# Gate matrix turned on chip, the value rows fetched earlier, and work moved between VectorE, ScalarE and GpSimd

**Profile.** The page is one execution under the profiler, slowest core; times in us unless marked ns, Lnnn a source line. Parts: engine busy times, 40 slices in busy tenths (PEclk is TensorE's granted clock), DMA queues, the critical chain, the costliest instruction groups (busy, mean ns, idle before and its releaser), DMA issues.

```text
span 968.4 us, 21612 instructions
## 1 busy us (share of the span) xinstructions
PE 877.0 (91%) x7340; PEld 788.8 (81%) x7340; DVE 653.4 (67%) x1509; ACT 449.2 (46%) x1132; POOL 374.7 (39%) x449
## 2 busy tenths in 40 slices
PE   7799753898899998999898999999999999999996
PEld 6688653787799787799787799788888999999994
DVE  6577322678667677677578677533778877777775
ACT  4345221454455463454464464543335544555555
POOL 2351210375585574585475585652110011100001
PEclk9999885999999998999899999999999999999999
DMA  8544895223233322323322324115156111621211
GB/s 237 155 148 127 4 102 190 68 83 88 91 86 89 101 84 88 100 78 100 101 72 88 99 78 120 57 55 183 58 154 218 43 43 54 217 62 48 52 45 34
DMA packets 104736, 94.37 MB, mean 97 GB/s; under 512 B 55878, under 2 KB 78920, under 8 KB 104648
## 3 DMA queue, kind: packets, MB, share of 16 engines
q1 hardware_dynamic: 100168, 79.58, 32.1%
q0 software_dynamic: 4192, 13.66, 3.8%
q10 hardware_dynamic: 288, 0.00, 0.0%
HBM read 67.73 MB, written 25.56 MB: 96 GB/s over the span
## 4 chain that ended last, share of the span: by engine, by line
PE 62%; DVE 9%; issue 8%; SPq 7%; POOL 6%; DMA 4%; ACT 3%; DVEq 0%; POOLq 0%; ACTq 0%
SPq L720 4%; PE acc_b L372 4%; PE acc_b L374 4%; PE acc_b L373 4%; PE acc_a L372 4%; PE acc_a L374 3%; PE acc_a L373 3%; PE misc L366 3%; PE misc L367 3%; PE misc L368 3%; PE attn L366 2%; PE attn L368 2%; PE attn L367 2%; PE acc_a L366 2%; POOL padding L986 2%
## 5 line engine op out<-in xcount | busy, mean ns | idle before, releaser
L372 PE MATMUL acc_b<-xT_w,w 128*128 128x384 f32 x256 | 90.9, 355 | 41.3 <-DVE ab L2144 40.3
L1063 POOL DMA_INDIRECT out<-row_out,ids_i x24 | 25.4, 1058 | 219.4 <-DVE row_out L2272 210.8
L1536 ACT ACTIVATE ew<-raw_e 128x1024 fp32r (+1 forms) x92 | 93.3, 1051 | 13.6 <-issue 11.2
L934 POOL TENSOR_TENSOR scores<-scores,row_inv 128x256 f32<-128x256 f32 x96 | 64.1, 688 | 89.7 <-DVE row_inv L2092 73.0
L372 PE MATMUL acc_a<-xT_w,w 128*128 128x384 f32 x256 | 89.4, 349 | 3.2 <-ACT ab L1536 2.6
L374 PE MATMUL acc_b<-xT_w,w 128*128 128x384 f32 x256 | 89.0, 348 | 0.0
L373 PE MATMUL acc_b<-xT_w,w 128*128 128x384 f32 x256 | 88.9, 347 | 0.0
L372 PEld LDWEIGHTS acc_b<-xT_w,w 128*128 128x128 f32 x256 | 50.1, 196 | 45.4 <-DVE ab L2144 41.9
L374 PE MATMUL acc_a<-xT_w,w 128*128 128x384 f32 x256 | 86.6, 338 | 0.0
L373 PE MATMUL acc_a<-xT_w,w 128*128 128x384 f32 x256 | 86.5, 338 | 0.0
L1562 ACT ACTIVATE scores<-scores,neg_max 128x132 f32<-128x132 f32 x192 | 75.0, 394 | 14.9 <-DVE neg_max L2082 14.9
(11 more groups left out here) (405 smaller groups left out, 3050.8 us busy)
## 6 DMA issues: line engine op xcount, KB each, us to landing
raw_e<-in_moe_w SPq DMA_DIRECT2D x24, 512.0 KB, 8.2
raw<-in_moe_w SPq DMA_DIRECT2D x16, 512.0 KB, 5.5
gate_rows<-gate_T SPq DMA_DIRECT2D x30, 256.0 KB, 4.3
x_in<-routed SPq DMA_DIRECT2D x100, 64.0 KB, 1.9
v_nat<-in_v SPq DMA_DIRECT2D x24, 256.0 KB, 3.1
x_mid<-x_out SPq DMA_DIRECT2D x24, 256.0 KB, 2.1
x_in<-x_mid SPq DMA_DIRECT2D x24, 256.0 KB, 2.9
q_nat<-in_q SPq DMA_DIRECT2D x80, 64.0 KB, 2.3
```

What stands on the lines that cost most here:

```text
L372: pe.matmul(o, w_hi, x_hi, start=start, stop=False, skip_group_check=True)
L934: pool.tensor_tensor(p, p, row_inv[:, at].unsqueeze(2).broadcast_to([P, 4, HALF]), ALU.mult).then_inc(probs_normal, 1)
L1536: return act.activation(o, i, ACT.Copy)
```

**Old kernel.**

| | before |
|---|---|
| measured, median of 3 (lowest to highest) | 965.1 us (963.51 to 966.16) |
| the profiled execution: its time, its span | 970.02 us, 968.4 us |
| TensorE / VectorE / ScalarE / GpSimd busy | 877.0 / 653.4 / 449.2 / 374.7 us |
| mean granted clock of TensorE | 0.963 |
| share of the chain that ended last: issuing at L720 | 4% |
| TensorE at acc_b L372 waiting for VectorE's ab L2144, 80 to 640 us | 38.7 us in 4 waits, longest 26.3 |
| ScalarE's sum of a logit product (L1625) | 0.63 us each |

**Reference program.**

```python
scores = scale * q @ k.T
keep = is_sink | ((rel >= 0) & (rel < window))
a = softmax(where(keep, scores, -1e9))
x = merge_heads(a @ v)                      # 3072 x 512
x = ((x @ w1) * (x @ w2) @ w3) @ w_out      # 512 -> 1024 -> 1024 -> 512
logits = x @ w_gate + modality_bias[modality_id]   # w_gate 512 x 8
e_idx = argmax(logits); gate = softmax(logits)[e_idx]
out[mask_e] = gate * (relu(x[mask_e] @ ew1[e]) @ ew2[e])   # 8 experts, d_ff 1024
```

**Change tried.**

- The gate matrix is no longer turned by a transfer of elements. VectorE turns it in blocks of 32 x 32 (gate_32), one transfer stores that, and four transfers of runs of 32 elements write gate_T.
- The transfer of v for a tile is issued before the stores and the q and k loads that stood ahead of it.
- In batches 1 to 3 ScalarE, not VectorE, copies the sinks of v (v_sink).
- Expert 7's logits go from VectorE to GpSimd (product) and ScalarE (sum); the low parts of u of chunks 2 and 3 go from GpSimd to VectorE.
- The predicated copy of the scores takes two heads in one instruction.
- At the start and at the end of the MoE stage some steps change places; the second tile of the first expert's second unit is loaded on ScalarE's queue.

```diff
@@ -68,6 +68,7 @@
     gate_T = nc.dram_tensor("gate_T", (E, DM), F32, kind="Internal").ap()
+    gate_blocks = nc.dram_tensor("gate_blocks", (P, 32), F32, kind="Internal").ap()
@@ -166,6 +167,7 @@
         unread = sb("unread", [P, DM], BF16)
+        gate_32 = sb("gate_32", [P, 32])
         gate_sb = sb("gate_sb", [P, KD, E])
@@ -314,14 +316,14 @@
         slot_of = (0, 1, 2, 3, 4, 0, 1, 4)
-        by_product = [(e, j) for j in range(GT) for e in range(4)] + [(e, j) for e in (5, 6) for j in range(GT)]
-        by_vector = [(e, j) for e in (4, 7) for j in range(GT)]
+        by_product = [(e, j) for j in range(GT) for e in range(4)] + [(e, j) for e in (5, 6, 7) for j in range(GT)]
+        by_vector = [(4, j) for j in range(GT)]
         ROUTED_GROUPS = GROUPS - 1
...
-            return (2 * g + (e > 4) if e in (0, 1, 4, 5, 6, 7) else 0) + 1 + (slot_of[e] == GATE_TURNED)
+            return (2 * g + (e > 4) if e in (0, 1, 4, 5, 6, 7) else 0) + 1 + 5 * (slot_of[e] == GATE_TURNED)
@@ -329,7 +331,7 @@
-        POOL_LO = (2, 3, 5, 6)
+        POOL_LO = (5, 6)
@@ -630,7 +632,7 @@
                 if g == 0 and e < 4:
-                    sp.wait_ge(gate_in[GATE_TURNED], 16)
+                    sp.wait_ge(gate_in[GATE_TURNED], 16 * 5)
                 elif e in (5, 6):
@@ -638,7 +640,7 @@
                 elif g > 0:
-                    sp.wait_ge(logit_ve, vector_no(g - 1, 7, GT - 1) + 1)
+                    sp.wait_ge(product_done, product_no(g - 1, 7, GT - 1) + 1)
                 sp.dma_start(gate_homes[slot_of[e]], gate_T[e, :].partition_broadcast(P)).then_inc(gate_in[slot_of[e]], 16)
@@ -704,6 +706,8 @@
             load_v(tiles[2])
+            sp.wait_ge(bias_ready, 2)
+            sp.dma_start(gate_blocks[:, :], gate_32[:, :]).then_inc(gate_in[GATE_TURNED], 16)
             sp.wait_ge(w3T_full, 4)
@@ -711,7 +715,10 @@
             load_v(tiles[3])
-            sp.dma_start(gate_T[:, :], w_gate.rearrange("d e -> e d"), allow_slow_non_contiguous=True).then_inc(gate_in[GATE_TURNED], 16)
+            sp.wait_ge(gate_in[GATE_TURNED], 16)
+            for b in range(4):
+                sp.dma_start(gate_T.rearrange("e (c b j) -> b e c j", c=KD, b=4)[b],
+                             gate_blocks.rearrange("(b c e) j -> b e c j", b=4, c=KD)[b]).then_inc(gate_in[GATE_TURNED], 16)
@@ -723,8 +730,6 @@
                     load_qk(tiles[t.no + 2])
-                if t.no + 1 < TILES:
-                    load_v(tiles[t.no + 1])
                 if QB < t.no + 2 < TILES and (t.no + 2) % QB == 1:
@@ -733,16 +738,20 @@
                         load_gate(g - 1, e)
+                load_v(tb)
                 store_x(ta)
...
+                load_v(tc)
                 store_x(tb)
...
+                if tc.no + 1 < TILES:
+                    load_v(tiles[tc.no + 1])
                 store_x(tc)
@@ -772,7 +781,7 @@
                 else:
-                    sp.wait_ge(logit_ve, len(by_vector) * ROUTED_GROUPS)
+                    sp.wait_ge(product_done, len(by_product) * ROUTED_GROUPS)
                 sp.dma_start(x_in[:, par, :], routed[bass.ds(first * REGION + par * P, P), :]).then_inc(slot_in[par], 16)
@@ -781,9 +790,8 @@
             sp.wait_ge(gates_done, 1)
-            for tile in range(2):
-                sp.wait_ge(X_full[tile], 1)
-                load_quarters(first * REGION + EXPERT_ROWS + tile * P, tile)
+            sp.wait_ge(X_full[0], 1)
+            load_quarters(first * REGION + EXPERT_ROWS, 0)
@@ -1005,14 +1013,13 @@
                 if g > 0:
-                    for j in range(GT):
-                        product(g - 1, 5, j)
+                    for e in (5, 6):
+                        for j in range(GT):
+                            product(g - 1, e, j)
                 next_tile(tb)
-                mlp_uT(g, 2)
                 if g > 0:
                     for j in range(GT):
-                        product(g - 1, 6, j)
-                mlp_uT(g, 3)
+                        product(g - 1, 7, j)
                 normalise(tb, 0)
@@ -1030,12 +1037,9 @@
                 product(g - 1, e, 2)
-            for j in range(GT):
-                product(g - 1, 5, j)
-            mlp_uT(g, 2)
-            for j in range(GT):
-                product(g - 1, 6, j)
-            mlp_uT(g, 3)
+            for e in (5, 6, 7):
+                for j in range(GT):
+                    product(g - 1, e, j)
             mlp_uT(g, 5)
@@ -1319,15 +1323,16 @@
                     pe.wait_ge(h_lo, 8 * u + k)
-                if k == 0:
+                if k == 0 and 0 in chunks:
                     for tile in range(tiles):
                         pe.wait_ge(X_lo[tile], u + 1)
-                for c in range(KD):
+                for c in chunks:
                     if k == 0:
...
                                   xT_hi[:, c, 0:n], xT_lo[:, c, 0:n], c == 0, c == KD - 1)
-                mm.then_inc(h_full, 1)
+                if KD - 1 in chunks:
+                    mm.then_inc(h_full, 1)
@@ -1468,12 +1473,13 @@
             mlp_x2(g, 2, 2, 3)
+
             last_gates(1)
-
-            unit_h(0, 2, 0)
+            unit_h(0, 2, 0, (0, 1))
             last_turned(2)
+            unit_h(0, 2, 0, (2, 3))
+            last_gates(2)
             unit_h(0, 2, 1)
-            last_gates(2)
             unit_h(0, 2, 2)
@@ -1595,6 +1601,13 @@
                 copy(xT_w[:, 0, :, j * P:(j + 1) * P], x_in[:, 0, 0:DM].rearrange("p (c n) -> p c n", c=KD)).then_inc(xT_hi_done, 1)
+
+            def take_v_sinks(b):
+
+                act.wait_ge(v_sink_own, b + 1)
+                act.wait_ge(attn_full, QB * b + 1)
+                act.wait_ge(v_sink_ready, b)
+                copy(v_sink[:, :], v_sink_raw[:, :]).then_inc(v_sink_hi, 1)
@@ -1749,9 +1762,14 @@
                         logit(g - 1, 6, j)
+                if tb.i == 1 and tb.b > 0:
+                    take_v_sinks(tb.b)
                 mlp_uT(g, 3)
+                mlp_a(g, 4)
+                if g > 0:
+                    for j in range(GT):
+                        logit(g - 1, 7, j)
                 exps(tb, 0)
-                mlp_a(g, 4)
                 exps(tb, 1)
@@ -1804,6 +1822,9 @@
             mlp_a(g, 4)
+            logit(g - 1, 7, 0)
+            logit(g - 1, 7, 1)
+            logit(g - 1, 7, 2)
             mlp_uT(g, 4)
@@ -1825,8 +1846,8 @@
             act.wait_ge(x2_full, TILES)
+            last_turned(2)
             unit_h(0, 2, 0)
-            last_turned(2)
             unit_h(0, 2, 1)
@@ -1834,6 +1855,16 @@
                 unit_h(0, 2, k)
+            first = act.value_load(first_i[0:1, 0:1], min_val=0, max_val=E - 1)
+            for r in row_sent:
+                act.wait_ge(r, TILES // GT * 16)
+            act.wait_ge(gates_done, 1)
+            act.wait_ge(X_full[1], 1)
+            second_rows = routed[bass.ds(first * REGION + EXPERT_ROWS + P, P), :]
+            for part in range(4):
+                act.dma_start(x_in[32 * part:32 * part + 32, 1, 0:DM].rearrange("j (f m) -> j f m", f=4),
+                              second_rows[:, P * part:P * part + P].rearrange("(f j) m -> j f m", f=4)).then_inc(slot_in[1], 16)
+            act.dma_start(x_in[:, 1, DM:ROW], second_rows[:, DM:ROW]).then_inc(slot_in[1], 16)
             unit_x(1, 0)
@@ -2015,6 +2046,7 @@
                 ve.wait_ge(bias_ready, 1)
+                ve.transpose(gate_32[:, :], gate_sb[:, :, :].rearrange("p c e -> p (c e)")).then_inc(bias_ready, 1)
@@ -2051,8 +2083,9 @@
                 ve.wait_ge(v_sink_own, b + 1)
-                ve.wait_ge(attn_full, QB * b + 1)
-                ve.tensor_copy(v_sink[:, :], v_sink_raw[:, :]).then_inc(v_sink_hi, 1)
+                if b == 0:
+                    ve.wait_ge(attn_full, 1)
+                    ve.tensor_copy(v_sink[:, :], v_sink_raw[:, :]).then_inc(v_sink_hi, 1)
                 ve.wait_ge(v_sink_hi, b + 1)
@@ -2072,11 +2105,11 @@
                 ve.wait_ge(scores_masked, 4 * t.no + 2 * g + 2)
+                two_heads = [P, 2, 2, HALF]
                 for odd in range(2):
-                    for hh in range(2):
-                        at = hh * REACH + SEEN + SINKS
-                        seen_own = sbank[g][odd][:, at:at + HALF].unsqueeze(1).broadcast_to([P, 2, HALF])
-                        cp = ve.copy_predicated(halves(scores[:, 4 * g + odd + 2 * hh, SINKS:]), mine, seen_own)
+                    seen_own = sbank[g][odd][:, 0:2 * REACH].rearrange("p (h n) -> p h n", h=2)[:, :, SEEN + SINKS:]
+                    cp = ve.copy_predicated(scores[:, 4 * g + odd:4 * g + odd + 3:2, SINKS:].rearrange("p h (a n) -> p h a n", a=2),
+                                            mine.unsqueeze(1).broadcast_to(two_heads), seen_own.unsqueeze(2).broadcast_to(two_heads))
                 cp.then_inc(scores_read, 1)
@@ -2297,14 +2330,14 @@
             take_w3T(2)
+            fold_parts(0)
             mask_scores(t[0], 0)
...
-            fold_parts(0)
             sums(t[0], 0)
             sums(t[0], 1)
```

(20 more changed lines are left out.)

**After the run.** Change in run time: -6.2%.

The changed kernel takes 904.81 us (median of 4 runs, 904.11 to 905.99) against 965.10 us for the kernel before on the same chip (963.51 to 966.16; a fourth execution, 980.64 us, fell in a slower state and is left out): a ratio of 0.9378, 95% interval 0.9358 to 0.9399, or 60 us less. That is outside the range of the forecast (920 to 944) on the fast side.

The account below looks back on a forecast made before the run. The prediction took TensorE to bound the kernel nearly everywhere, so gains come where it stands still. It summed 26 + 4 (early hole) + 3 (steady groups) + 1 (ends) = 34 us off, forecasting 931 us, range 920 to 944.

Parts of the forecast that it names:

- the early hole: Between 100 and 160 us, where TensorE idles 32 us: the 26.3 us wait gone and some 4 us more gained.
- the steady groups: The repeated groups after the early part: work moved between VectorE, GpSimd and ScalarE nearly balances, a net 3 us gained.
- the ends: The ends of the kernel: 1 us gained.
- I take the 26.3 us as gone, and some 4 us more: TensorE's early wait of 26.3 us vanishes; 4 us more come from idle time at 100 to 120 and the lower clock.
- VectorE loses three sink copies of 3.5 us that lie on the chain: In the steady groups: VectorE sheds these copies and expert 7's sums, takes low parts instead; part of the net 3 us.
- The feared loss: Expert 7's products delay every group about 5 us, seven times, and padding keeps most of the early hole: near 975 us.
- some 20 us at the 218 GB/s seen: Time for the padding's data to move; started 30 to 40 us sooner, it should end near 115 to 120 us.

**Why the prediction was wrong.**

The main cause of the 60 us is the transfer that turned the gate matrix element by element. With that part alone changed the kernel took 927.7 us against 964.8, so it is worth 37 us. The order in which v is fetched is the second, 949.0 against 963.7 alone (15 us); the reordering at the start of the kernel (two subtractions of low parts of weights ahead of the masks) is the third, 957.8 against 964.8 (7 us). They add to 59 us, and the three together on the kernel before took 905.0 us, the time of the whole change (904.8). The forecast took 34 us off: 30 for the early hole, 3 for the steady groups, 1 for the ends.

- **"I take the 26.3 us as gone, and some 4 us more" for the early hole: right in mechanism, 7 us short in size.** The single-element transfer kept the DMA engines busy at 1 GB/s between 100 and 120 us, the padding behind it took 38.8 us to issue, and q and k came only at 157 us; in the kernel after those padding transfers are issued in 1.1 us. TensorE's wait of 26.3 us, for VectorE, which itself stood waiting for k (28.9 us), went. But the stretch from the store of tile 2's attention to that of tile 5's (107.4 us before) lost 38.7 us with the gate matrix alone changed: 32.7 idle, because a second wait of 5.8 us in the same stretch went too, and 5.9 us of matmuls at a granted clock of 0.83. The forecast named both (6.2 us idle between 100 and 120, the clock of 0.83 and 0.50) and gave them 4 us. The Trainium skill, "DMA: Bandwidth & Descriptors", section "Rules for kernel authors", says that a transfer whose last dimension is not contiguous becomes one descriptor per element, and to rearrange it; the trace agrees, with 3800 fewer packets under 512 B after the change (52078 for 55878, for a matrix of 4096 elements). Here 16 KB so written held the queue for over 30 us.

- **"In the steady groups the balance is small ... the net at 3 us": this is the step that failed.** That sum was made of work moved between engines. The change also issues v ahead of the eight q and k transfers of a later tile, and the prediction has no term for that. The trace before had it: TensorE stood six times, 13.5 us in all, before the values of the last tile of a group. The profile names no releaser for these waits. At the one looked at, VectorE's last instruction for these products ends at 182.6; v was issued at 182.4, landed 3.1 us later, and TensorE started at 185.7. With the old order alone put back into the changed kernel the waits were back (14.4 us), the clock fell behind most of them (7.5 us more of busy time) and the time rose from 904.8 to 928.1 us; with the new order alone in the kernel before the time fell by 15 us. The steady groups (store of tile 5 to that of tile 23) gained 14.5 us in the traces, not 3, and all of it is the order of v: the moved work that the 3 us stood for (with the wider mask copies) cost 4 to 5 us there (411.2 us with only gate matrix, order of v and start changed, 415.8 with everything).

- **"VectorE loses three sink copies of 3.5 us that lie on the chain": true, and worth nothing measurable.** With the copies back on VectorE the kernel took 906.6 us against 904.8. ScalarE does the copy in 0.64 us, but it starts only when GpSimd has prepared the sinks, and GpSimd comes to that later than before; VectorE waited 17.2 us for the three copies, and 15.0 us for GpSimd with the copies back on it (5.0 in the kernel before). Being on the chain made the copy replaceable by another wait, not free.

- **The feared loss, expert 7's products on GpSimd delaying the normalising and SyncE's order by 5 us a group, did not happen at that size.** With that exchange undone the kernel took 906.0 us, not told from 904.8; the steady groups took 416.4 us against 415.8. All moves but the order of v together cost under 1 us a group.

- **"The ends at 1 us": short.** The end gained 2.9 us in the traces, and the start, for which the forecast has no term, 5.5 to 7 us: two subtractions of low parts of the folded weights, for which TensorE waited 4.0 and 0.9 us, now go ahead of the masks. With that reordering alone the kernel took 957.8 us against 964.8.

- **The padding "some 20 us at the 218 GB/s seen":** too slow. Freed of the element transfer, the DMA engines moved up to 382 GB/s while the padding ran. The 218 was a mean over 20 us with the DMA engines busy for 0.68 of them; from 145 to 150 us they moved 368 GB/s in the kernel before too.

- **Open:** in the four kernels with the element transfer an engine also stood for 3 to 8 us near it with no releaser in the records (VectorE 7.6 us from 102 to 109.6 in the kernel before, TensorE 7.1 us with the gate matrix put back). Apart from the waits for v, no such stop showed in the six with short blocks. That it goes with the element transfer is seen; what was waited for is not. Open too: the order of v gave 15 us in the kernel before, but putting the old order back into the changed kernel cost 23. By the sum of parts, the kernel before with the gate matrix and the start changed would take some 921 us (an estimate, 927.7 less 7), and the changed kernel with the old order of v took 928.1, so the other moves seem to cost 7 us more where v comes late.

**What to carry to other kernels.**

A tiny transfer of single elements costs what stands behind it on its queue: look for a stretch in which the DMA engines are busy at 1 GB/s, and sum every wait of the compute engines in it, with the clock, not the longest one only. Where a matmul waits with no releaser in the records, compare its start with the landing of each of its operands' transfers: the one that lands just before is the suspect, and one run with the issue order changed settles it. Here issuing it ahead of less urgent loads cost nothing. Work moved off an engine pays only if the engine then has nothing else to wait for; three of the parts here brought all of the gain. Undo parts singly and also build the few that seem to matter by themselves: only that kernel (905.0 us) showed that the rest brought nothing.

**What the runs showed of the hardware.**

TensorE's granted clock fell after a wait of 2.9 us, in the kernel with the old order of v put back: TensorE stood from 215.2 to 218.1 us, ran at a granted clock of 0.50 (1.2 GHz) from 220 to 222, and was back at full clock from 224 on. In the kernel before, a wait of 2.7 us at 183 to 185.7 was followed by a clock of 0.50 from 188 to 190. Of the twelve waits for v in these two kernels (1.6 to 2.9 us) nine were followed by a clock of 0.50: all seven of over 2.6 us, and two of the five under 1.9 us. The six of one kernel cost about half as much again as they lasted (14.4 us of waiting, 7.5 us of slower matmuls). The Trainium skill, "TensorE: Matmul & The Clock Gate", section "HAM oscillation — how this bites in real kernels", describes short waits for transfers that return the array to the lower clock each time; the traces agree for the waits of 2.6 to 2.9 us, and only in part for the shorter ones.

Three issues of padding, 4.4 MB, took SyncE 46 us behind the single elements and 4.7 us behind short blocks. So a long issue on SyncE's row was here a sign of what went before it, not of the transfer named.

The same rounding copy of 96 x 512 elements took VectorE 0.41 us at 53.5 us, while GpSimd stood idle, and 3.52 us at 509.4 us, while GpSimd worked; in the kernel before the three copies in the steady groups all took 3.5 us. Beside GpSimd's work ScalarE took 0.64 us for it. So VectorE's duration of an instruction is read together with what GpSimd does at the time.
